# Keys by values, one head at a time, in a linear attention and two MoE layers

## What was changed

KV computes each head by itself. Head 0 has the 64 stationary columns of its keys, moves 65 columns (a column of ones, its values) and writes partitions 0 to 63 at columns 64 to 128 of the bank; head 1 moves its values and a column of ones that stands behind them, and writes partitions 64 to 127 at columns 0 to 64. For both the sums of the exponentials land in column 64. The tile of the values has a column of ones at either end. The off-diagonal blocks are not computed.

```diff
-        vn[1], at = place("vn1", at, [P, SJ, P + 1])
+        vn[1], at = place("vn1", at, [P, SJ, P + 2])
...
-                sp.dma_start(v[:, 0:FULL, 0:P], v4_d[b, c]).then_inc(loads(b, c)[2][0], 16)
-                sp.dma_start(v[0:TAIL, FULL, 0:P], v1_d[b, c]).then_inc(loads(b, c)[2][0], 16)
+                sp.dma_start(v[:, 0:FULL, 1:P + 1], v4_d[b, c]).then_inc(loads(b, c)[2][0], 16)
+                sp.dma_start(v[0:TAIL, FULL, 1:P + 1], v1_d[b, c]).then_inc(loads(b, c)[2][0], 16)
...
-                lambda: nc.gpsimd.memset(vn[0][:, :, P:P + 1], 1.0),
+                lambda: nc.gpsimd.memset(vn[0][:, :, 0:P + 2:P + 1], 1.0),
...
-                    nc.vector.tensor_scalar_add(kden[:, :], ps[:, P:P + 1], EPS_SUM).then_inc(k_den, 1)
+                    nc.vector.tensor_scalar_add(kden[:, :], ps[:, D:D + 1], EPS_SUM).then_inc(k_den, 1)
...
                     for h in range(2):
                         rows = slice(h * D, (h + 1) * D)
-                        last = nc.vector.tensor_scalar(m.bd[rows, rows], ps[rows, rows], kinv[rows, 0:1], None, ALU.mult)
+                        cols = slice((1 - h) * (D + 1), (1 - h) * (D + 1) + D)
+                        last = nc.vector.tensor_scalar(m.bd[rows, rows], ps[rows, cols], kinv[rows, 0:1], None, ALU.mult)
...
                     for j in range(SJ):
                         rows = slice(0, P if j < FULL or b else TAIL)
-                        last = nc.tensor.matmul(ps[:, 0:P + 1], m.ekS[rows, j, :], m.v[rows, j, :], start=j == 0, stop=j == SJ - 1)
+                        for h in range(2):
+                            cols = slice((1 - h) * D, (1 - h) * D + D + 1)
+                            head = slice(h * D, (h + 1) * D)
+                            last = nc.tensor.matmul(ps[head, cols], m.ekS[rows, j, head], m.v[rows, j, h * (D + 1):(h + 1) * (D + 1)],
+                                                    start=j == 0, stop=j == SJ - 1)
```

More of the change, by code:

```diff
@@ L383, in build @@
         kT[1], at = place("kT1", at, [P, S])
-        vn[1], at = place("vn1", at, [P, SJ, P + 1])
+        vn[1], at = place("vn1", at, [P, SJ, P + 2])
         assert at <= quad_at
         kT[0], at = place("kT0", quad_at, [P, S])
-        vn[0], at = place("vn0", at, [P, SJ, P + 1])
+        vn[0], at = place("vn0", at, [P, SJ, P + 2])
         for i in range(2):
@@ L408, in build @@
         qn_al, al = place("qn_alone", al, [P, KC, SJ, 2, D])
-        vn_al, al = place("vn_alone", al, [P, KC, SJ, P + 1])
+        vn_al, al = place("vn_alone", al, [P, KC, SJ, P + 2])
         ek_al, al = place("ek_alone", al, [P, KC, SJ * P])
@@ L871, in _ @@
                 lambda: nc.gpsimd.memset(ek_al[:, :, S:SJ * P], 0.0),
-                lambda: nc.gpsimd.memset(vn_al[:, :, :, P:P + 1], 1.0),
+                lambda: nc.gpsimd.memset(vn_al[:, :, :, 0:P + 2:P + 1], 1.0),
                 lambda: nc.gpsimd.memset(bd_al[:, :, :], 0.0),
@@ L875, in _ @@
                 lambda: nc.gpsimd.memset(qn[1][TAIL:P, FULL], 0.0),
-                lambda: nc.gpsimd.memset(vn[0][:, :, P:P + 1], 1.0),
-                lambda: nc.gpsimd.memset(vn[1][:, :, P:P + 1], 1.0),
+                lambda: nc.gpsimd.memset(vn[0][:, :, 0:P + 2:P + 1], 1.0),
+                lambda: nc.gpsimd.memset(vn[1][:, :, 0:P + 2:P + 1], 1.0),
                 lambda: nc.gpsimd.memset(vn[0][TAIL:P, FULL], 0.0),
```

## The program it belongs to

```python
# attention: q, k, v of 8 batches x 8 heads x 576 tokens x 64
q_s = exp(q - max(q, axis=-1)); q_s = q_s / (sum(q_s, axis=-1) + 1e-9)
k_s = exp(k - max(k, axis=2));  k_s = k_s / (sum(k_s, axis=2) + 1e-9)
kv = einsum('bhsd,bhse->bhde', k_s, v)
x = einsum('bhsd,bhde->bhse', q_s, kv)
# then, on 4608 tokens x 512
y = relu(x @ w_in) ** 2 @ w_out                    # 512 -> 2048 -> 512
yn = y / sqrt(mean(y * y) + 1e-6) * rms_g
out = (silu(yn @ w_gate) * (yn @ w_val)) @ w_out2  # 512 -> 1536 -> 512
```

## The kernel as it stood

| | |
|---|---|
| time, median of 3 runs | 1673.07 us (1672.58 to 1673.17) |
| the profiled execution's own time, its span | 1674.19 us, 1672.5 us |
| PE busy | 1651.7 us (99%) |
| PE weight loads (PEld) busy | 1510.2 us (90%) |
| DVE / ACT / POOL busy | 1156.5 (69%) / 617.1 (37%) / 595.0 us (36%) |
| share of PE in the chain that ended last | 92% |
| PE from 112 to 419.5 us, where most KV rounds lie | 307.50 us busy of 307.50 |
| idle time of PE ahead of the 280 KV passes of the 28 later units | 0.0 us |

### One profiled run, no edit

One profiled execution on the slowest core, in us unless ns is written; L12 is line 12 of the kernel. 1 busy time (PEld: TensorE's weight loads), 2 busy tenths in 40 slices (PEclk: granted clock), 3 DMA queues, 4 the chain that ended last, 5 costly groups with the idle time before them and its releaser, 6 DMA issues.

```text
span 1672.5 us, 26402 instructions
## 1 busy us (share of the span) xinstructions
PE 1651.7 (99%) x9926; PEld 1510.2 (90%) x9926; DVE 1156.5 (69%) x1749; ACT 617.1 (37%) x1056; POOL 595.0 (36%) x470
## 2 busy tenths in 40 slices
PE   7999999999999999999999999999999998999999
PEld 6999999999988888888888988988998988999999
DVE  6687667666576778888766565556555568877775
ACT  5544334433333323333334333323333344344432
POOL 3554323332102225342247644556455553000000
PEclk9999999999999999999999999999999999999999
DMA  7685546554553454434342323232331344434441
GB/s 251 195 255 174 173 153 193 173 170 146 201 177 88 121 170 126 119 115 127 113 155 72 104 92 111 91 127 82 107 101 57 104 136 163 140 126 151 150 137 56
DMA packets 151743, 230.07 MB, mean 138 GB/s; under 512 B 11840, under 2 KB 75840, under 8 KB 151616
## 3 DMA queue, kind: packets, MB, share of 16 engines
q1 hardware_dynamic: 151616, 228.38, 42.0%
HBM read 143.39 MB, written 84.93 MB: 137 GB/s over the span
## 4 chain that ended last, share of the span: by engine, by line
PE 92%; DVE 2%; POOL 2%; issue 1%; DMA 1%; ACT 1%; SPq 0%; DVEq 0%; POOLq 0%; ACTq 0%
PE bank L1814 16%; PE bank L1815 16%; PE bank L1816 16%; PE bank L1900 7%; PE bank L1901 7%; PE bank L1902 7%; PE bank L1990 5%; PE bank L1992 5%; PE bank L1991 5%; PE bank L1788 2%; PE bank L1807 2%; PE bank L1803 1%; PE bank L1836 1%; PE bank L1835 1%; PE bank L1837 1%
## 5 line engine op out<-in xcount | busy, mean ns | idle before, releaser
L1814 PE MATMUL bank<-TR,SW 128*128 128x512 f32 (+1 forms) x840 | 308.6, 367 | 0.3 <-DVE TR L1553 0.3
L1816 PE MATMUL bank<-TR,SW 128*128 128x512 f32 (+1 forms) x840 | 308.7, 368 | 0.0
L1815 PE MATMUL bank<-TR,SW 128*128 128x512 f32 (+1 forms) x840 | 308.6, 367 | 0.0
L1814 PE MATMUL bank<-TAR,SA 128*128 128x288 f32 x784 | 248.5, 317 | 0.1
L1815 PE MATMUL bank<-TAR,SA 128*128 128x288 f32 x784 | 231.1, 295 | 0.0
L1816 PE MATMUL bank<-TAR,SA 128*128 128x288 f32 x784 | 230.6, 294 | 0.0
L1900 PE MATMUL bank<-GH,W 128*128 128x512 f32 x576 | 224.2, 389 | 0.4 <-DVE GH L1458 0.4
L1901 PE MATMUL bank<-GH,W 128*128 128x512 f32 x576 | 224.2, 389 | 0.0
L1902 PE MATMUL bank<-GH,W 128*128 128x512 f32 x576 | 224.2, 389 | 0.0
L1145 ACT ACTIVATE GH<-g 128x512 fp32r<-128x512 f32 x144 | 91.1, 633 | 241.6 <-DVE g L1453 159.1
L1990 PE MATMUL bank<-SW,OA 128*128 128x256 f32 x630 | 178.9, 284 | 0.2 <-DVE SW L1627 0.2
(11 more groups left out here) (176 smaller groups left out, 3340.4 us busy)
## 6 DMA issues: line engine op xcount, KB each, us to landing
h_scratch<-hb SPq DMA_DIRECT2D x128, 288.0 KB, 2.6
hst<-h_scratch SPq DMA_DIRECT2D x144, 256.0 KB, 2.7
araw<-a_scratch SPq DMA_DIRECT2D x18, 1536.0 KB, 6.8
a_scratch<-group SPq DMA_DIRECT2D x72, 256.0 KB, 2.0
xst<-xn_scratch SPq DMA_DIRECT2D x10, 1024.0 KB, 5.4
xn_scratch<-x SPq DMA_DIRECT2D x9, 1024.0 KB, 5.4
a_scratch<-group SPq DMA_DIRECT2D x48, 192.0 KB, 1.9
out<-ost SPq DMA_DIRECT2D x36, 256.0 KB, 2.0
```

What stands on the lines that cost most here:

```text
L1814: nc.tensor.matmul(ps[:, 0:w], w_hi[:, cc], x_hi[:, c], start=opens and c == 0, stop=False, skip_group_check=True)
L1815: nc.tensor.matmul(ps[:, 0:w], w_lo[:, cc], x_hi[:, c], start=False, stop=False, skip_group_check=True)
L1816: last = nc.tensor.matmul(ps[:, 0:w], w_hi[:, cc], x_lo[:, c], start=False, stop=c == 1, skip_group_check=True)
```

## Forecast, written ahead of the run

The prediction took TensorE to bound the kernel: 1673 us, minus 3 for shorter rounds, plus 11 for changes of the array's shape, about 1681 us, with a range from 1664 to 1690.

## Measured

Change in run time: -0.45%.

The changed kernel takes 1665.39 us (median of 5 runs, 1664.26 to 1666.84) against 1672.87 us (1672.58 to 1673.17) of the kernel before: ratio 0.9955, interval 0.9944 to 0.9966. It is 7.5 us faster. 1681 us were predicted.

The account below looks back on a forecast made before the run.

Parts of the forecast that it names:

- TensorE bounds this stretch: Where the keys-by-values rounds run, TensorE is busy almost without a gap, so whatever a round costs there moves the kernel's end.
- The body of a round: Twenty half-width passes of a keys-by-values round: about 1.0 us instead of 1.12, 0.1 saved a round, 3 us in all.
- both cases: Streaming of a round's twenty passes: 1.08 us if one head follows the other, 0.6 to 0.7 if they run side by side.
- twenty loads at an estimated 50 ns: Weight loads of a keys-by-values round: half a load estimated at 50 ns, twenty of them at 1.0 us.
- The change of shape, 0.4 us a round: Going to 64 columns and back in each of 28 rounds: 0.2 us a change, 0.4 a round, 11 us in all.
- The way to the other side: Strongest case against the forecast: heads side by side in the keys-by-values rounds, no drain at 64 columns, about 1661 us.
- side by side without a price for the shape: In the keys-by-values rounds both heads run together and 64 columns drain nothing: 0.45 us saved a round, about 1661 us.
- side by side with it: In the keys-by-values rounds both heads run together, but changing to 64 columns drains TensorE: the kernel ends near 1674 us.
- The first batch: The keys-by-values rounds of the first batch: the change adds under 1 us there.

## Afterwards

### Why the prediction was wrong

**Main cause of the outcome.** The two heads' passes, on different halves of the array's columns, run side by side, their weight loads too. In the changed kernel a pass costs 30.5 ns on average; with all passes of one head ahead of those of the other, and nothing else changed, it costs 52 ns on average and the kernel takes 1678.9 us instead of 1665.4. Twenty passes at 30.5 ns are 0.61 us, where ten full-width passes took 1.12. Of the 0.5 us so saved, 0.3 is given back at the changes of shape, and 0.2 is left. In five of the 28 rounds a wait for ScalarE of another 0.2 us disappears behind the change of shape, so that the 28 rounds together save 6.4 us. With the first batch left as before, so that only these rounds changed, the gain was 5.2 us (interval 3.3 to 7.5).

**TensorE bounds this stretch: right.** PE is busy for the whole of it before and after, and the later stages start earlier by what the rounds saved: the last pass that depends on keys by values started at 420.0 us before and at 411.8 after, and the profiled kernel's end moved by the same 8 us, to within 1 us. "Busy" hid one thing, though: the five waits, which don't show as idle time, as the durations of the matmuls before them run on.

**The body of a round, "about 1.0 us", 0.1 saved: the step that failed.** The prediction had both cases, 1.08 us for one head after the other and 0.6 to 0.7 us side by side, and held the second back because of the weight loads: twenty loads at an estimated 50 ns. For loads of the same half 50 ns was close: they stand 55 to 60 ns apart, and the kernel with one head after the other, whose round has a body of about 1.0 us, took 1678.9 us, near the 1681 predicted. Wrong was adding all twenty up. Loads of different halves start 6 to 9 ns apart, 27 ns on average over the round, and the body is 0.61 us. That is 0.4 us a round, 11 us in 28 rounds, most of the 15.6 us between 1681 and 1665.4. The page "TensorEngine Tiling (Array Packing)" of the Trainium skill says, under Key Properties, that different tiles can execute weight loads and matmuls in parallel. The traces agree: 6 to 9 ns between the loads of two halves, 55 to 60 between those of one half.

**The change of shape, 0.4 us a round: right in kind, too high by a quarter, and near by luck.** It was read from the last block of a first-batch round, which has 64 rows instead of 128: that round took 1.51 us, not 1.12. Only half of those 0.39 us lie at the two changes. About 0.1 lies at the start of the round, where TensorE had waited, and 0.1 between the two 64-row passes themselves, which have the same shape and stand 0.21 us apart in place of 0.11:

```profile
26.37 0.49 PE L1788 MATMUL bank<-vn_alone,ekS_alone 64*128 64x129 f32 x2
```

The change to 64 columns costs more than these two did. A full-width transpose in the middle of a round costs 0.30 us more in the timeline, and 7.1 us of time in 28 rounds, than the same transpose at its start; the ends of a round of the changed kernel add up to 0.3 us. At 0.3 instead of 0.4 us the 28 rounds pay 8 to 9 us, not 11. The same section of the Trainium skill's page says that a change of tiling mode, not of tile, drains TensorE, and these numbers agree.

**The way to the other side.** The prediction named two: side by side without a price for the shape (1661 us), and side by side with it (1674 us; its own terms, 0.45 us saved and 0.4 paid a round, give about 1672). The second is what the chip does, and it came out at 1665: the body was at the lower end of 0.6 to 0.7 us, the price of the shape was 0.3, the waits in five rounds disappeared (1 us), and the first batch, forecast to lose up to 1 us, didn't lose.

**The first batch: wrong sign, size open.** Its KV rounds lie on a chain that goes through ScalarE and back, and a round there became shorter too, 1.05 us instead of 1.48. The changed kernel with the first batch computed as before reached the first product 0.4 us later in its profile and took 1667.1 us, 1.7 more than with it changed. The intervals of the two times overlap, and the clock differed between the executions, so more than 0.4 us isn't shown.

### What to carry to other kernels

When a matmul's stationary operand holds two independent blocks of which only the diagonal is used, two half-width matmuls that alternate between the halves cost about half the time here (61 ns a pair, 112 before), but only if they alternate: grouped by block, twenty of them took 1.0 us against 1.12, and the kernel got slower (1678.9 us against 1672.3). Each visit to the half-width shape costs about 0.3 us of TensorE's time for there and back, so such passes belong together, with no full-width pass between them; a visit needs enough passes to pay for it (here ten pairs save 0.5 us). When a price is built from a load time, ask separately whether loads of different parts of the array add up. And when a price is read from a stretch that took longer than expected, look at the single distances in it before all of it is put down to one cause.

### What the runs showed of the hardware

- The next pass of a half came 57 to 60 ns after its last, whether the two halves alternated (pairs 7 to 9 ns apart) or not, and with 65 as with 33 moving columns. Float32 passes this narrow are bound by something other than streaming; the load of 64 columns is the likely cause, which no run changed alone.
- The first half-width load behind full-width work came 0.22 us after the start of a pass with 288 columns, whose like stand 0.13 apart, and 0.20 us after that of a transpose, whose like stand 0.11 apart: 0.09 us late in both cases.
- A matmul of 64 rows right behind another of 64 rows stood 0.21 us from it, where 128 rows stood 0.11 apart.
- A wait of TensorE can stand in the profile without idle time: in five rounds of the kernel before, the first pass came 0.24 us after the pass ahead of it instead of 0.13, its load waited 0.18 us for ScalarE, and PE counts as busy throughout.
- Where the low clock falls differs between executions. Kernels that do the same work in the first 28 us ran at 1.2 GHz to about 11 us and from 18.1 to 21.5 (the kernel before, idle for 2.19 us until 18.23), and to about 15 us only (the kernel with the first batch's rounds as before, whose longest idle time from 17 to 22 us was 0.75 us). They reached the first product at 27.99 and 26.37 us. Before the first clock record of a trace the granted clock reads 1.00 even where transposes stand 0.21 us apart, twice their distance at 2.4 GHz.
